# Two series of expert tiles instead of one in a fused attention, FFN and top-1 expert kernel

### What does this kernel compute?

```python
def _moe_ref(x, w_in, w_out):                      # x 2304x512, w_in 512x2048, w_out 2048x512
    h = x @ w_in
    g = np.maximum(h, 0.0) + np.log1p(np.exp(-np.abs(h)))
    return (g @ w_out).astype(np.float32)

def _moe2_ref(x, w_skip, w_gate, w1, w2):          # w1 8x512x1024, w2 8x1024x512
    do_compute = x @ w_skip > 0
    out = x.copy()
    xc = x[do_compute]
    logits = xc @ w_gate
    e_idx = np.argmax(logits, axis=1)
    ...
    gate_w = probs[np.arange(len(xc)), e_idx]
    for e in range(E):
        mask = e_idx == e
        if not mask.any():
            continue
        h = np.maximum(xc[mask] @ w1[e], 0.0)
        y[mask] = gate_w[mask, None] * (h @ w2[e])
    out[do_compute] = xc + y
    return out.astype(np.float32)
```

### What was edited?

The rows of the first five blocks are sorted before the last block is over. During the last block VectorE now orders the experts (those with a full tile of 64 rows first, then those with any rows) and makes the tables of a first, "early" series: the full tiles of the first five blocks, of at most four experts. Their weights are loaded once those tables are there and the halves of the FFN's weights that they overwrite are used up. The early tiles run right behind the last row products. The last block's routing is put between the parts of early tile 0, and VectorE makes the tables of a "later" series, with the rest of each expert's rows, behind the end of tile 0. SyncE closes the sections instead of ScalarE. Rows are loaded two tiles ahead into four buffers, in one load that also serves as the kept row, and VectorE copies them to `x` for the turn. Inside a tile the second hidden half is split around the turn of the first, and ScalarE makes the copy of `hT`. Buffers of the experts move into those of the FFN; `turned_y` has one bank instead of two; in every block `ranks` moves from chunk 12 to 10 and `place` from 13 to 11.

```diff
@@ SyncE
             sp.wait_ge(s["tally_ready"], 1)
+            for p in range(SLOTS):
+                done = F // 2 if p < 2 else F
+                with sp.If(entry(sp, ROWS, p, N) > 0):
+                    sp.wait_ge(s["hidden_ready"], LAST + done)
+                    load_w1(p, w1_loaded)
+                    sp.wait_ge(s["g_used"], LAST + done)
+                    load_w2(p, w2_loaded)
+            store_rows(BLOCKS - 1)
+            sp.wait_ge(s["tally_ready"], 2)
+            for e in range(E):
+                sp.dma_start(x_sorted[bass.ds(entry(sp, FIRST_FREE, e, E * EACH - ROUND), ROUND), :], empty[:])\
+                  .then_inc(s["closed"], 16)
...
@@ TensorE
+            def tile(g, gap, p, reloaded=False, routed=False):
...
+                pe.wait_ge(c["xT_ready"], g + (gap + 1))
+                pe.wait_ge(w1_here[slot][0], 16)
+                hidden_part(slot, 0, range(K)).then_inc(c["hidden_ready"], 1)
+                route(lambda n: turn_rows(n, TILES - 1))
+                pe.wait_ge(w1_here[slot][1], 16)
+                hidden_part(slot, 1, range(0, K // 2))
+                turn_h(g, 0)
+                route(router_parts)
+                hidden_part(slot, 1, range(K // 2, K)).then_inc(c["hidden_ready"], 1)
+                turn_x(g + (gap + 1))
+                route(router_logits)
+                pe.wait_ge(c["result_ready"], g + AHEAD)
...
+                out_part(slot, 0, 0)
+                turn_h(g, 1)
+                out_part(slot, 0, 1)
+                route(ranks)
...
+                out_part(slot, 1, 0)
+                out_part(slot, 1, 1).then_inc(c["out_ready"], 1)
...
+            rows_chunk(BLOCKS - 1, F - LAG)
+            last_rows(0)                       # chunks 14 and 15 of the rows' first 128
+            turn_x(0)
+            last_rows(1)
+            turn_rows(BLOCKS - 1, 0)
+            last_rows(2)
+            turn_rows(BLOCKS - 1, 1)
+            pe.wait_ge(s["hidden_used"], F * BLOCKS)
+            pe.wait_ge(s["tally_ready"], 1)
...
+            with pe.If(tiles_of[0] > 0):
+                tile(0, 0, 0, routed=True)
+                with pe.If(tiles_of[0] > 1):
+                    with pe.Fori(1, tiles_of[0]) as j:
+                        tile(j, 0, 0)
+                early_series(1)
+            pe.sem_inc(c["x_turned"], 1)
+            pe.wait_ge(s["tally_ready"], 3)
+            early_tiles = all_early(pe)
...
+            turn_x(early_tiles + AHEAD)
+            for p in range(E):
+                count = entry(pe, TILES_LEFT, p)
+                with pe.If(count > 0):
...
+                        tile(begins + j, AHEAD, p, reloaded=p >= SLOTS)
@@ ScalarE
+            def tile(series, number, g, gap):
+                relu(g, 0)
+                copy_hT(g, 0)
+                load_ahead(series, number, g, gap)
+                relu(g, 1)
+                copy_xT(g + (gap + 1))
+                copy_hT(g, 1)
+            n = BLOCKS - 1
+            act.wait_ge(s["tally_ready"], 1)
+            act.wait_ge(s["sorted"], 16 * TILES * n)
+            act.wait_ge(s["blank"], 16)
+            load_x(0, 0, 0)
+            round_g(F * BLOCKS - 1, F - 1)
+            act.wait_ge(c["x_loaded"], 16)
+            load_x(0, 1, 1)
+            copy_rows(n, 0)
+            copy_xT(0)
+            copy_rows(n, 1)
...
+            act.wait_ge(s["tally_ready"], 3)
+            act.wait_ge(s["sorted"], 16 * TILES * BLOCKS)
+            act.wait_ge(s["closed"], 16 * E)
...
+            load_x(1, 0, early_tiles + AHEAD)
@@ VectorE
+                    if not more and f == PLACED + 1:
+                        order_experts()
+                    if not more and f == PLACED + 2:
+                        early_tables()
...
+            copy_x(0)
+            copy_x(1)
+            choose(BLOCKS - 1)
+            place(BLOCKS - 1)
+            dve.wait_ge(s["slots_ready"], BLOCKS)
+            step.then(nc.vector.tensor_copy(tiles[:, FIRST_FREE:FIRST_FREE + E], base[0:1, 0, :]))
+            dve.sem_inc(s["tally_ready"], 1)
+            early_tiles = all_early(dve)
+            with dve.If(early_tiles > 0):
+                finish(0, 0)
+            later_tables()
+            with dve.If(early_tiles > 1):
+                with dve.Fori(1, early_tiles) as number:
+                    copy_x(number + 1)
+                    finish(number, 0)
+            with dve.If(early_tiles > 0):
+                dve.sem_inc(c["x_copied"], 1)
+            copy_x(early_tiles + AHEAD)
+            later_tiles = all_later(dve)
+            with dve.If(later_tiles > 0):
+                with dve.Fori(0, later_tiles) as number:
+                    copy_x(early_tiles + number + (AHEAD + 1))
+                    finish(early_tiles + number, AHEAD)
```

More of the change, by code:

```diff
@@ L109, in build @@
                       x_stored, sem, sb, ps, (B, H, S, D, PAIRS, JP, CH, FULL, TAIL, SCALE, DM, FF, E))
[L110 removed]
+            rest(nc, x_heads, x_sorted, out, w1, w2, ident, win, wout, x_raw, router,
                  x_stored, PAIRS, feed, sem, sb, ps, (N, DM, FF, E, EF))
@@ L592, in _, with rest @@
                     copy_probs(p - 1, "p4end")
-def rest(nc, x_heads, x_sorted, out, w1, w2, ident, win, wout, x_raw, router, tiles,
+def rest(nc, x_heads, x_sorted, out, w1, w2, ident, win, wout, x_raw, router,
          x_stored, PAIRS, feed, sem, sb, ps, sizes):
@@ L607, in rest @@
     ROOT, SHIFT, REST = 3.0 ** -0.5, 0.25 * 3.0 ** 0.5, 13.0 / 16.0
[L608 to L670, removed]
@@ new lines, in rest @@
+    y = sb(feed, "y", [P, TILES, DM + 2])
+    x_parts = sb(feed, "x_parts", [P, 4 * K, T], F32R)
+    mag = sb(feed, "mag", [P, 2, T])
+    u = sb(feed, "u", [P, 2, T])
+    log = sb(feed, "log", [P, 2, T])
+    square = sb(feed, "square", [P, 2, T])
+    series = sb(feed, "series", [P, T])
+    small = sb(feed, "small", [P, T], U32)
+    g = sb(feed, "g", [P, 2, T])
+    g_high = sb(feed, "g_high", [P, RING, T], F32R)
+    g_low = sb(feed, "g_low", [P, RING, T], F32R)
+    yT = sb(feed, "yT", [P, K, T])
@@ new lines, in rest @@
+    first = sb(feed, "first", [P, TILES, 1])
+    computed = sb(feed, "computed", [P, TILES, 1])
+    chosen = sb(feed, "chosen", [P, TILES, E])
+    chosen_bf = sb(feed, "chosen_bf", [P, TILES, E], BF16)
+    total = sb(feed, "total", [P, TILES, 1])
+    base = sb(feed, "base", [P, TILES + 1, E])
+    slot_of = sb(feed, "slot_of", [P, TILES, E])
+    slot_f = sb(feed, "slot_f", [P, TILES, 1])
+    slot = sb(feed, "slot", [P, TILES], I32)
+    token = sb(feed, "token", [P, TILES])
+    EACH = N + ROUND
@@ new lines, in rest @@
+    MOST = ((N - T) // ROUND, N // ROUND + E - 1)
+    shared = sb(feed, "shared", [P, DM + 2])
+    empty = shared[ROUND:2 * ROUND, :]
+    ends = itertools.accumulate((0, 3 * E, E, E, E, E, E, E * E, 5 * E, 4 * E, 2 * E, E + 1, E) + 3 * (MOST[1] + AHEAD,))
+    (tally, eighths, ones_8, key, rank, place_number, at_place, early, later, begin, offset, change,
+     tile_number, tile_rows, row) = (shared[0:1, a:b] for a, b in itertools.pairwise(ends))
+    tally_i = sb(feed, "tally_i", [1, 2, E], I32)
@@ new lines, in rest @@
+    tally, begin = (a.rearrange("p (v e) -> p v e", e=E) for a in (tally, begin))
+    at_place = at_place.rearrange("p (a e) -> p a e", e=E)
+    early = early.rearrange("p (v e) -> p v e", e=E)
+    later = later.rearrange("p (v e) -> p v e", e=E)
+    change = change.rearrange("p (o e) -> p o e", o=1)
+    place_number, tile_number, tile_rows, row = (a.rearrange("p (g o) -> p g o", o=1)
+                                                 for a in (place_number, tile_number, tile_rows, row))
+    FULL_TILES, ROWS, EXPERT, FIRST_EARLY, UNTIL_EARLY = range(0, 5 * E, E)
@@ new lines, in rest @@
+    TILES_LEFT, LOAD, FIRST_LATER, UNTIL_LATER, FIRST_FREE = range(5 * E, 10 * E, E)
+    FIRST_ROW = (10 * E, 10 * E + MOST[0] + AHEAD)
+    tiles = sb(feed, "tiles", [1, FIRST_ROW[1] + MOST[1] + AHEAD], I32)
+    assert 3 * E * E <= T and (MOST[1] + AHEAD) * E <= T
+    compared = parts[0:1, 0:E * E].rearrange("p (a b) -> p a b", b=E)
+    spread = parts[0:1, 0:3 * E * E].rearrange("p (v a b) -> p v a b", v=3, b=E)
+    hidden = ps(feed, "hidden", [P, 2, BANK])
+    rows_out = ps(feed, "rows_out", [P, TILES, DM])
@@ new lines, in rest @@
+    whole_w2 = [sb(late, f"whole_w2_{i}", [P, FF // P, DM]) for i in range(2)]
+    sb(late, "place_of_x_raw", [P, K, T])
+    sb(late, "place_of_router", [P, K, GROUP])
+    sb(late, "place_of_y", [P, TILES, DM + 2])
+    other_x = sb(late, "other_x", [P, 2 * K * T])
+    w1_sb = [whole_w1[i % 2][:, :, i // 2 * EF:(i // 2 + 1) * EF] for i in range(SLOTS)]
+    w2_sb = [whole_w2[i % 2][:, i // 2 * (EF // P):(i // 2 + 1) * (EF // P), :] for i in range(SLOTS)]
+    assert BLOCKS % 2 == 0
+    WIDE = 2 * AHEAD * (DM + 2)
@@ new lines, in rest @@
+    rows = other_x[0:ROUND, 0:WIDE].rearrange("p (b d) -> p b d", b=2 * AHEAD)
+    x = other_x[0:ROUND, WIDE:WIDE + DM]
```

(170 more changed lines are left out.)

359 lines of the change are left out of this document (194 added, 165 removed).

### What did one profiled run look like?

How to read it: one execution, slowest core, us unless ns; L and a number is a source line. 1 busy time by engine, 2 the same in 40 slices (tenths; PEclk the granted TensorE clock), 3 DMA queues, 4 the chain that set the end, 5 groups by cost and what they waited for, 6 DMA issues and landing times.

```text
span 745.0 us, 12825 instructions
## 1 busy us (share of the span) xinstructions
PE 678.5 (91%) x3994; PEld 528.8 (71%) x3994; DVE 431.9 (58%) x1032; ACT 399.5 (54%) x975; POOL 158.8 (21%) x217
## 2 busy tenths in 40 slices
PE   6999999999989999999999999999999999308894
PEld 4565555565579898888988898898889898205452
DVE  4676666766466676667666665765676566401222
ACT  3667676667565656565656565566566655201110
POOL 2867667676500000001000100100010001100000
PEclk9999999999999999999999999999999999658998
DMA  9454755553110002000200020002001000166841
GB/s 199 109 152 138 181 150 132 158 132 106 48 59 1 1 0 86 1 1 10 84 0 0 8 84 0 0 1 84 0 12 43 0 0 3 49 207 229 261 143 37
DMA packets 79851, 54.20 MB, mean 73 GB/s; under 512 B 61256, under 2 KB 64328, under 8 KB 79808
## 3 DMA queue, kind: packets, MB, share of 16 engines
q1 hardware_dynamic: 74992, 49.02, 22.5%
q10 hardware_dynamic: 3040, 3.32, 1.6%
q0 software_dynamic: 1776, 1.33, 0.6%
HBM read 41.83 MB, written 16.14 MB: 78 GB/s over the span
## 4 chain that ended last, share of the span: by engine, by line
PE 56%; DVE 6%; issue 3%; DMA 3%; ACT 2%; ACTq 2%; DVEq 0%; POOL 0%; POOLq 0%
PE hidden L820 9%; PE hidden L822 8%; PE hidden L821 8%; PE rows_out L835 8%; PE rows_out L833 8%; PE rows_out L834 8%; PE expert_out L940 3%; DMA tile_x<-x_sorted 2%; PE tile_hidden L922 2%; PE turned_y L844 1%; DVE log L1095 1%; DVE g L1096 1%; DVE series L1092 1%; PE misc L853 1%; ACTq L1039 1%
## 5 line engine op out<-in xcount | busy, mean ns | idle before, releaser
L820 PE MATMUL hidden<-x_high,w_in_high 128*128 (+1 forms) x384 | 132.9, 346 | 6.5 <-DVEq L1098 6.0
L822 PE MATMUL hidden<-x_high,w_in_low 128*128 (+1 forms) x384 | 129.5, 337 | 0.0
L821 PE MATMUL hidden<-x_low,w_in_high 128*128 (+1 forms) x384 | 129.3, 337 | 0.0
L964 ACT ACTIVATE mag<-hidden 128x384 f32<-128x384 f32 x96 | 47.1, 491 | 151.7 <-PE hidden L822 151.5
L835 PE MATMUL rows_out<-w_out_high,g_low 128*128 128x512 f32 x288 | 114.1, 396 | 0.0
L833 PE MATMUL rows_out<-w_out_high,g_high 128*128 128x512 f32 x288 | 113.4, 394 | 0.4 <-DVE g_low L1105 0.4
L834 PE MATMUL rows_out<-w_out_low,g_high 128*128 128x512 f32 x288 | 113.4, 394 | 0.0
L779 POOL DMA_INDIRECT x_sorted<-y,slot x18 | 19.3, 1071 | 420.9 <-DVE slot L1147 417.2
L820 PEld LDWEIGHTS hidden<-x_high,w_in_high 128*128 128x128 f32 x384 | 72.1, 188 | 15.3 <-DVEq L1098 8.5
L442 ACT ACTIVATE probs<-scores,neg_max 128x128 f32<-128x128 f32 (+3 forms) x128 | 67.0, 530 | 22.1 <-DVE neg_max L518 18.3
L264 POOL TENSOR_SCALAR probs<-probs,inverse 128x128 f32<-128x128 f32 (+3 forms) x128 | 65.6, 531 | 53.6 <-DVE inverse L539 53.6
(11 more groups left out here) (151 smaller groups left out, 1052.8 us busy)
## 6 DMA issues: line engine op xcount, KB each, us to landing
w<-in_moe_w_dram SPq DMA_DIRECT2D x12, 1024.0 KB, 8.6
x_heads<-x_pair SPq DMA_DIRECT2D x16, 288.0 KB, 2.1
x_raw<-x_heads SPq DMA_DIRECT2D x6, 768.0 KB, 5.6
out_dram<-y SPq DMA_DIRECT2D x6, 768.0 KB, 4.0
q_nat<-in_q_dram SPq DMA_DIRECT2D x32, 128.0 KB, 2.6
v_nat<-in_v_dram SPq DMA_DIRECT2D x32, 128.0 KB, 2.4
stage<-in_moe_w_in_dram SPq DMA_DIRECT2D x8, 512.0 KB, 4.1
stage<-in_moe_w_out_dram SPq DMA_DIRECT2D x8, 512.0 KB, 3.8
```

Of the source, the lines that this page charges most:

```text
L820: nc.tensor.matmul(o, win["high"][:, k, cols], high, start=(k == 0), stop=False)
L821: nc.tensor.matmul(o, win["high"][:, k, cols], low, start=False, stop=False)
L822: last = nc.tensor.matmul(o, win["low"][:, k, cols], high, start=False, stop=(k == K - 1))
```

### How fast was the old version?

| what | before |
|---|---|
| time, median of 3 (lowest to highest) | 746.22 us (746.01 to 746.48) |
| time of the profiled execution | 746.75 us |
| its span | 745.0 us |
| mean granted TensorE clock | 0.973 |
| PE / DVE / ACT / POOL busy | 678.5 / 431.9 / 399.5 / 158.8 us |
| last row product ends | 635.87 us |
| first expert matmul (L922) starts | 670.2 us |
| last expert output product ends | 735.99 us |
| expert tiles | 7 (L922 has 224 matmuls from 670.2 us on, 32 for a tile) |

### What was predicted before the run?

A serial chain, no engine, was taken to bound the 100.1 us from last row product to last output product. The terms sum to 78 us, a saving of 22, giving 724 us, between 715 and 733.

### Did it help?

Faster: a run takes 1.0% less time than it did.

The changed kernel takes 739.32 us (median of 4, 738.01 to 740.72), the kernel before 746.35 us beside it (746.01 to 747.58). The ratio is 0.9898 with a 95% interval of 0.9879 to 0.9917: faster by 1.0%, where 724 us had been forecast.

The account below looks back on a forecast made before the run.

Parts of the forecast that it names:

- seven tiles: Expert tiles behind the last row product: seven at 8.3 us instead of 8.70, as the wait for the hT copy closes, 58 us.
- turns and routing between the tiles: Between the expert tiles: turns and routing products, the router product alone 0.89 us, about 5 us in all.
- wait for the first rows: Among the last row products: a wait for the first 64 rows, loaded beside weight traffic, about 4 us.
- early tables in the last block: In the last block: about 34 extra steps of 0.18 us on an already busy VectorE, about 3 us.
- later tables ahead of a copy: In the early series: the later tables stand ahead of the copy of tile 2's rows, 3.5 us.
- gap between the series: Between early and later tiles: load, copy, turn and copy follow one another, 4.5 us.
- lost in the blocks' loop: First five blocks: they should not move, as their routing steps only move by two chunks.
- a serial chain with TensorE idle: From last row product to last output product, 100.1 us: a serial chain bounds the kernel; TensorE idles in 39 us.
- the unchanged end: Behind the last output product: the end of the kernel stays as it is.
- strongest way to a slower kernel: Moved routing steps and single turned_y bank cost TensorE 5 us in each of six blocks, about 754 us; slower: chance 0.03.

### Why was the prediction wrong?

The direction was right: the kernel became faster. The amount was not: 7.0 us instead of 22, and 739.32 us lies outside the 715 to 733.

**The main cause of the outcome.** Before the change TensorE made no expert product from the end of the last rows, 635.87 us, to 670.2 us. Now three of the seven tiles run while the last block is routed and its sections are closed. With the early series taken out and all else kept the kernel took 754.5 us, 15.2 us more than the 739.3 and slower than the 746.4 before. That is the gain. It was cut down to 7 us by waits of TensorE that the change brings, and by the slower clock behind three of them, 6.7 us in all. The largest of these losses stands in tile 1: VectorE makes the later tables ahead of copying the next rows, TensorE waits 5.6 us and then works at the half clock, 8.1 us together. With the copy ahead of the tables the kernel took 732.5 us, 6.9 us less.

Term by term, from the end of the last row product before (635.87 us) to the end of the last output product, in us:

| term of the sum | forecast | measured after |
|---|---|---|
| seven tiles | 58 | 61.1 (7 x 8.73) |
| turns and routing between the tiles | 5 | 3.7 |
| wait for the first rows | 4 | 2.7 |
| early tables in the last block | 3 | 5.5 (4.1 wait, 1.4 clock) |
| later tables ahead of a copy | 3.5 | 8.1 (5.6 wait, 2.5 clock) |
| gap between the series | 4.5 | 7.6 (4.8 wait, 2.8 clock) |
| lost in the blocks' loop | 0 | 1.3 |
| ahead of tile 0 | 0 | 2.6 |
| sum | 78 | 92.6 (92.1 from the trace) |

How the measured ones are worked out: the last hidden chunk starts at 630.00 us instead of 624.58, of which 1.3 were lost earlier; its 12 products take 3.43 us instead of 2.07. In tile 1 the hidden products end at 664.24 us and the turn starts at 669.88; the turn and the rest of that tile take 7.06 us (669.88 to 676.94), and some 4.6 in the undisturbed tiles (705.72 to 710.32). Between the series 685.53 to 690.30 us is the gap, and 24 products take 5.39 us instead of 2.59.

- **What bounds the kernel there.** That the stretch behind the last rows is a serial chain with TensorE idle was right, and so were the count of seven tiles and the unchanged end: 9.0 us from the last product to the end of the span before, 8.8 after.
- **The clock, which no term had.** Every term was priced at full clock, although tile 0 of the kernel before already took 5.75 us for the 32 hidden products that take 3.45 later on. After the new waits the granted clock was 0.66 (630 to 635 us), 0.50 (670 to 675) and 0.71 (690 to 700). With products nobody reads put into the gap between the series it stayed at 1.00, and the 24 products behind it took 2.74 us instead of 5.39. In the Trainium skill the page "TensorE: Matmul & The Clock Gate", section "Why this matters for your kernels", advises against idle gaps between bursts of matmuls for this reason; the trace agrees. The slow stretches are 6.7 of the 14 us missed, the largest kind. These are the slow stretches of one traced execution. In those with an edit that acts only behind tile 0, TensorE also ran slowly around the turns ahead of tile 0 (clock 0.51 from 645 to 650 us with the copy ahead of the tables), and tile 0 started some 3 us later. So the clock's share differs between executions by about that much.
- **Two waits mis-sized.** The later tables were forecast at 3.5 us as a wait and held TensorE for 5.6, since VectorE reaches them only at 663.7 us, behind the end of tile 0. The early tables were forecast at 3 us and held it for 4.1. Splitting these over two chunks let the last hidden chunk start 2.5 us earlier and gave 3.0 us to the wait behind it: 740.3 us, no gain.
- **The tile itself.** It was to shrink from 8.70 to 8.3 us, as the wait for the copy of hT closes. The wait did close, yet the tile takes 8.73 us: 32 hidden products now take 3.60 to 3.82 us where they took 3.45, and the 16 of the output 3.73 to 3.76 where they took 3.65, as each group is cut by a turn. And of the two turns one had run in the wait before, so that it cost nothing; now both are on the path. That is 3 us for seven tiles. That the cuts cause the longer products was read from the rows, not tested by itself.
- **Nothing lost in the first five blocks.** Wrong by a little: the FFN starts 0.45 us earlier than before and is 1.3 us behind at 603 us. TensorE's idle time for `hidden_used` (VectorE's sign that an earlier hidden chunk is used up) grew from 6.0 to 11.3 us over all blocks, 3.6 of it in the last chunk. Which of the moved routing steps does it was not tried. The 30 us that were named as the strongest way to a slower kernel did not come.
- **Tile 0's start.** 2.6 us pass on TensorE between the last turn and the first expert product, in which it reads four counts from the tables and takes its branches. They are as long when the rows arrive earlier (737.5 us with that alone) and when the weights are issued 4.2 us later (740.3 us with the split tables), so they are not a wait for either. With the copy moved they were 1.6 us in the traced execution; what sets their length was not tested.

What lies behind these losses was not in the forecast either. With the copy moved, the first rows loaded earlier, the early tables split and the gap filled with half as many products, the kernel took 732.1 us, no less than with the copy alone (732.5), though the early series ended at 677.0 us instead of 685.5. The later series then waits for the last of SyncE's closings, which lands at 679.43 us. Part of that lateness comes from the split of the tables, with which SyncE starts on the weights at 634.03 us instead of 629.31; the other three together without it were not run.

### What carries over to other kernels?

Work that is moved into a hole is worth the hole less the waits that it brings along, and on TensorE such a wait can be paid for twice, once as idle time and once as slow products behind it, as the three longest were here (3.6, 5.6 and 4.8 us idle). So look for the small steps of another engine that stand ahead of the one copy TensorE needs, and put the copy first; here two lines of order were worth as much as the whole change. Before removing a second and a third wait, follow the next chain to its end: here it was an engine's queue with weights ahead of eight small stores.

### What did the runs show that was not expected?

- Issuing a transfer is not of a fixed price. SyncE needed 1.14 us for the first pair of weight loads, and 5.08 and 8.55 us for pairs behind them while the earlier ones were still under way. SyncE's timeline of the kernel after (from issue to landing such a load took 15.0 us in the median, 8.6 before):

```profile
629.31 1.14 SPq L769 DMA_DIRECT2D whole_w<-in_moe_w_dram  x2
...
637.09 5.08 SPq L777 DMA_DIRECT2D whole_w<-in_moe_w_dram  x2
...
646.75 8.55 SPq L777 DMA_DIRECT2D whole_w<-in_moe_w_dram  x2
...
661.22 10.69 SPq L795 DMA_DIRECT2D x_sorted<-shared  x8
```

  What stands behind such loads on the same engine starts late. The Trainium skill, "DMA: Bandwidth & Descriptors", section "Rules for kernel authors", says that spreading transfers over engines gives no bandwidth and only saves time in issuing them; that time is what counts here, but no run of the changed kernel moved the closings to another engine.
- Four small turns (0.43 us) in the middle of the gap between the series did not keep the clock up: it was 0.50 in the products behind them. With 44 and 20 passes of 0.12 us around the turns it stayed at 1.00.
- Around tile 0 the clock is not the same from one execution to the next. With 2.48 us of idle time ahead of the turn it stayed at 1.00 in the changed kernel, and with 2.46 us it fell to 0.51 in the kernel with the copy moved, though that edit acts only later. With the first rows arriving in time the idle time was gone, and tile 0 ran its first 16 products in 3.24 us instead of 1.95. A gain of 1 or 2 us there can't be read from one trace.
